# Stage 1: copying the last tile's products before, not after, the second chunk pair's rounding and sums

## The diff under test

In stage 1 two calls move. On ScalarE, in pair 1 of each tile, the copy of the last tile's products out of PSUM (`m_out1`, and for the first tile `y_out1`) comes before the two rounding squares of that pair (`raw_high1`) where it came after them. On VectorE, in pair 1 of each tile from the second on, `m_back1` comes before the pair's sums and low parts (`seven_sums1`) where it came after them. No instruction is added or taken away, and the waits in each function stay with it.

```diff
@@ seven_pair (ScalarE) @@
                 if p not in DVE_SQUARES:
                     act.activation(bank[(2 * p + 1) % BANKS][:, :], act_out[:, 1, :], ACT.Square).then_inc(second_squared, 1)
-                raw_high1(s, n, slot)
                 if p == 1 and known(t, 2):
                     y_out1()
                 elif p == 1:
                     m_out1(t - 1)
+                raw_high1(s, n, slot)
                 if p == 5:
                     row_copy(t - 1)
@@ tile1 (VectorE) @@
                 for p in range(PAIRS1):
-                    seven_sums1(t, p)
                     if p == 1 and not known(t, 2):
                         m_back1(t - 1)
+                    seven_sums1(t, p)
                     if p == 6:
                         reciprocal(t - 1)
                     sums_low(F1 * t + 2 * p, p % 2)
```

## What the kernel has to compute

```python
def _attn_ref(q, k, v, tau):
    qn = q / (np.linalg.norm(q, axis=1, keepdims=True) + 1e-06)
    kn = k / (np.linalg.norm(k, axis=1, keepdims=True) + 1e-06)
    s = kn.transpose(0, 2, 1) @ qn / tau
    s = s - s.max(-1, keepdims=True)
    a = np.exp(s)
    a /= a.sum(-1, keepdims=True) + 1e-09
    return (v @ a).astype(np.float32)

def _moe_ref(x, w_in, w_out):                       # w_in 256 x 2048, w_out 2048 x 256
    h = np.maximum(x @ w_in, 0.0)
    return (h * h @ w_out).astype(np.float32)

def _moe2_ref(x, w_gate, w_val, w_out, rms_g):      # d_ff 1536
    rms = np.sqrt(np.mean(x * x, axis=-1, keepdims=True) + 1e-06)
    xn = x / rms * rms_g
    g = xn @ w_gate
    silu = g * (1.0 / (1.0 + np.exp(-g)))
    val = xn @ w_val
    return (silu * val @ w_out).astype(np.float32)
```

## Where the time went without the edit

| | before |
|---|---|
| time, median of 3 | 1136.11 us (1135.2 to 1136.48) |
| profiled execution, time / span | 1133.9 / 1132.1 us |
| TensorE matmul busy | 1123.4 us (99%) |
| VectorE busy | 847.4 us (75%) |
| ScalarE busy | 698.8 us (62%) |
| GpSimd busy | 335.4 us (30%) |
| busy from 400 to 500 us (stage 1): PE / DVE / ACT / POOL | 99.38 / 87.09 / 84.97 / 44.21 us |
| granted TensorE clock | 1.00 |

### One profiled run, no edit

The page is one execution under the profiler, slowest core; times in us unless marked ns, Lnnn a source line. Parts: engine busy times, 40 slices in busy tenths (PEclk is TensorE's granted clock), DMA queues, the critical chain, the costliest instruction groups (busy, mean ns, idle before and its releaser), DMA issues.

```text
span 1132.1 us, 18835 instructions
## 1 busy us (share of the span) xinstructions
PE 1123.4 (99%) x6510; PEld 1003.1 (89%) x6510; DVE 847.4 (75%) x1372; ACT 698.8 (62%) x1116; POOL 335.4 (30%) x289
## 2 busy tenths in 40 slices
PE   9999999999999999999999999999999999999998
PEld 8899888988999889999888888888888888888898
DVE  6887888888888888888866666666667676676753
ACT  6776888788888788888745444343444444444433
POOL 0041474574343343343362010102101021010120
PEclk9999999999999999999999999999999999999999
DMA  9610111121110110111120100000000000100000
GB/s 364 253 48 1 33 55 56 30 66 57 29 38 29 30 37 28 28 38 29 29 103 29 56 19 20 19 19 20 33 21 19 19 19 19 37 19 14 19 11 24
DMA packets 26451, 51.45 MB, mean 45 GB/s; under 512 B 5496, under 2 KB 7696, under 8 KB 26000
## 3 DMA queue, kind: packets, MB, share of 16 engines
q1 hardware_dynamic: 25808, 50.09, 13.2%
q10 hardware_dynamic: 576, 0.52, 0.1%
HBM read 38.23 MB, written 12.37 MB: 45 GB/s over the span
## 4 chain that ended last, share of the span: by engine, by line
PE 78%; DVE 10%; ACT 7%; issue 4%; DMA 1%; ACTq 0%; DVEq 0%; SPq 0%; POOL 0%; POOLq 0%
PE bank L1121 16%; PE bank L1122 16%; PE bank L1123 16%; PE y_psum L1264 8%; PE y_psum L1266 8%; PE y_psum L1265 8%; PE bank L1128 2%; DVE right_lo L1013 2%; ACT right_hi L622 2%; DVE right_sum L966 1%; PE y_psum L1121 1%; PE y_psum L1123 1%; PE y_psum L1122 1%; DVE right_sum L964 1%; DVE right_sum L962 1%
## 5 line engine op out<-in xcount | busy, mean ns | idle before, releaser
L1013 DVE TENSOR_TENSOR right_lo<-right_sum,right_hi 128x1024 fp32r<-128x1024 f32 x148 | 198.9, 1344 | 50.4 <-ACT right_hi L622 26.8
L1097 DVE TENSOR_TENSOR right_raw<-bank,act_out 128x512 f32<-128x512 f32 x120 | 82.8, 691 | 126.8 <-PE bank L1123 124.6
L1264 PE MATMUL y_psum<-right_hi,left_hi 128*128 128x256 f32 x592 | 167.9, 284 | 4.2 <-DVE m_copy L976 4.2
L1265 PE MATMUL y_psum<-right_lo,left_hi 128*128 128x256 f32 x592 | 167.5, 283 | 0.0
L1266 PE MATMUL y_psum<-right_hi,left_lo 128*128 128x256 f32 x592 | 167.5, 283 | 0.0
L1121 PE MATMUL bank<-x_hi,w_hi 128*128 128x512 f32 (+1 forms) x384 | 148.8, 388 | 0.0
L1122 PE MATMUL bank<-x_lo,w_hi 128*128 128x512 f32 (+1 forms) x384 | 148.7, 387 | 0.0
L1123 PE MATMUL bank<-x_hi,w_lo 128*128 128x512 f32 (+1 forms) x384 | 147.7, 385 | 0.0
L800 ACT ACTIVATE act_out<-bank 128x512 f32<-128x512 f32 x120 | 71.3, 595 | 119.2 <-PE bank L1123 119.2
L426 POOL TENSOR_TENSOR x_lo<-x_raw,x_hi 128x512 fp32r<-128x512 f32 (+1 forms) x48 | 63.3, 1340 | 247.5 <-ACT x_hi L579 246.3
L622 ACT ACTIVATE right_hi<-right_sum 128x1024 fp32r<-128x1024 f32 x88 | 93.4, 1061 | 53.6 <-DVE right_sum L966 52.1
(11 more groups left out here) (165 smaller groups left out, 2625.4 us busy)
## 6 DMA issues: line engine op xcount, KB each, us to landing
x_raw<-vT SPq DMA_DIRECT2D x11, 512.0 KB, 3.7
normalised_x<-y SPq DMA_DIRECT2D x11, 512.0 KB, 2.7
x_raw<-normalised_x SPq DMA_DIRECT2D x11, 512.0 KB, 3.7
outT<-y SPq DMA_DIRECT2D x11, 512.0 KB, 2.7
qk_raw<-q SPq DMA_DIRECT2D x9, 512.0 KB, 9.0
qk_raw<-k SPq DMA_DIRECT2D x9, 512.0 KB, 10.3
rinv<-norm_row SPq DMA_DIRECT2D x11, 256.0 KB, 4.3
win_raw<-w_in SPq DMA_DIRECT2D x4, 512.0 KB, 11.3
```

Source lines behind the costliest of these rows:

```text
L1013: dve.tensor_tensor(right_lo[:, slot, RAW:, :], right_sum[:, slot, :, :], f32(right_hi[:, slot, RAW:, :]), ALU.subtract).then_inc(hidden_l ...
L1097: dve.tensor_tensor(raw, halves(bank[2 * k + 1][:, :]), halves(act_out[:, k, :]), ALU.mult).then_inc(hidden_done, 1)
L1264: pe.matmul(out, left[0], right[0], start=start, stop=False, skip_group_check=True)
L1265: pe.matmul(out, left[0], right[1], start=False, stop=False, skip_group_check=True)
```

## Timing with the edit

The edit cost 1.0% of the run time.

The kernel takes 1147.39 us (median of four runs, 1147.03 to 1147.92) against 1135.95 us for the kernel before, run beside it. The ratio is 1.0104, with a 95% interval of 1.0092 to 1.0116: the change makes the kernel 11.4 us slower.

The account below looks back on a forecast made before the run. TensorE was taken to bound stage 1, busy 99% of the span. Late tiles' 5 to 7 us plus 6 us for weight-splitting tiles minus 4.2 us gave about 8 us, some more for carried delays: 1145 us, range 1138.5 to 1153 us.

Parts of the forecast that it names:

- The waits that the change removes: Stage 1, tile edge: TensorE's five waits for VectorE's copy of the last tile's products, 4.2 us in all, should go.
- The late tiles: Sums begin 2.9 us later against 2.2 us slack at pair 3; TensorE stalls 0.6 to 0.9 us in about eight tiles.
- The credit for the removed waits: Stage 1: TensorE's removed waits for VectorE's copy were taken off the predicted cost in full, minus 4.2 us.
- the three tiles that split weights: Stage 1: the sums shift about 2.3 us, the elementwise engines have no slack; about 2 us per tile, 6 us together.
- the allowance for carried delays: Stage 1: some more time, given no separate size, where a delay carries into the next tile.
- The other side: Elementwise engines catch up before pair 3, only the waits fall away: 1132 us; faster by over 0.2% given 8%.

## Afterwards

### Why the prediction was right in its main line, and where it was not

The prediction was 1145 us (1138.5 to 1153), 84% for slower; the time is 1147.4 us. The cost was put at about 8 us, somewhat more for a delay that carries over, and is 11.4 us.

**The main cause.** The slowdown comes from putting VectorE's copy of the last tile's products ahead of its sums for the second pair. The sums need nothing of that copy, but an engine takes its instructions in order, so they now wait until TensorE has finished the last tile's products and GpSimd its normalising, and then for the copy itself. With only this move made the kernel took 1147.2 us, 11.7 us more than before; with only ScalarE's move it took 1138.4 us, 2.9 us more. And with both copies early, but VectorE's put behind its second sum, where it meets next to no wait, the kernel took 1141.4 us, and 1147.4 us once the wait alone was put back ahead of the first sum. Of 11.8 us, 5.9 us are thus the wait; the other 5.9 us come from ScalarE's move and the copy's work ahead of the remaining sums, in shares that no run separates. On top of VectorE's move ScalarE's adds nothing (1147.2 us without it, 1147.4 us with it). By the Trainium skill, "PSUM — Partial Sum Buffer", Engine vs sequencer instructions, the queues of ScalarE, VectorE and GpSimd are strictly first in, first out; the trace agrees, since the first sum starts behind the copy in the order of the program (copy at 495.48 us, sum at 496.35 us) though ScalarE's ReLU, which it reads, had ended at 493.58 us.

**The waits that the change removes.** It was said that TensorE's 4.2 us of waits for VectorE's copy would go. They did: the changed kernel has none. But TensorE now waits 10.3 us in 14 places for the low part of a pair's first chunk, and the 4.2 us did not come off the time, as is shown below.

**The late tiles.** It was said that the sums start 2.9 us later, that the slack in pair 3 is 2.2 us, and that TensorE stalls 0.6 to 0.9 us in each of about eight late tiles, 5 to 7 us. In the late tile at 480 to 540 us the sums start 2.86 us later, TensorE's wait in pair 3 is 0.60 us, and the tile takes 43.2 us instead of 42.3 us. The mechanism held. The number of tiles did not: seven come behind those that split weights, not eight. The first of them grew by 1.9 us, with a wait of 1.23 us in pair 3, and the other six by 5.75 us together, with waits of 0.60 to 1.16 us, so the seven grew by 7.65 us. One detail was off too. It follows from the prediction's times that VectorE stands idle for some 2 us at each copy, but it stands idle 0.24 us (0.51 us at most in a late tile whose copy waits for TensorE). The two elementwise engines no longer run ahead of TensorE, so they reach the copy late, and the lost lead does not show as idle time of VectorE.

**The credit for the removed waits: the term that was mis-sized.** It was said that the three tiles that split weights cost about 2 us each, 6 us, and that the 4.2 us of removed waits come off the sum. Of these waits 2.9 us lie in those three tiles (1.27, 0.95 and 0.68 us), so their net cost was put at about 3 us. They grew by 5.5 us (1.6, 2.3 and 1.6 us). The cost of some 2 us a tile was about right; the credit was not. The removed waits brought nothing there, because TensorE did not set the pace, though the prediction had it bound all of stage 1. A loop through the other engines did: the copies, the elementwise work up to pair 3, ScalarE's squares, the sums, the row's trip through memory, GpSimd's normalising, the next copies. In the second of these tiles the part from the squares to the next copy keeps its length, and the part ahead of the squares takes the whole delay:

| kernel, a tile that splits weights | copy to squares | copy to next copy |
|---|---|---|
| before | 9.07 us | 43.22 us |
| both early, VectorE's copy behind its second sum | 9.91 us | 44.03 us |
| the change | 11.27 us | 45.53 us |

The difference of the two columns is 34.1 to 34.3 us in all three. So this tile lost 2.3 us, although TensorE's wait of 0.95 us in it was gone. The sign was there before the change: ScalarE's copy waited 0.43 us and 0.15 us for GpSimd's normalising. This account of the loop is read from the traces; no run took the waits away alone. Nor is the second part of fixed length in every tile: in the third it took 34.2 us before and takes 33.0 us after, and why is open.

**What luck there was.** Without the credit the prediction's terms add up to 11 to 13 us, and the kernel lost 11.4 us. With it they gave about 8 us, and a tile too many and the allowance for carried delays made up for a part of it. The range held both.

**The other side.** The strongest case for a faster kernel was that the elementwise engines catch up before pair 3. They do not: the shift is 2.85 us at pair 3, as at pair 1.

What is open: how much of the late tiles' loss would go if pair 3 were lighter. With the squares moved behind the rounding the change cost 13.4 us, but ScalarE then waited 1.80 us for GpSimd in pair 4, which hides the answer.

### What to carry to other kernels

A copy that ends a tile waits for the last thing of that tile; put ahead of work that is ready, it turns an engine's lead into zero, and the whole chain behind it starts late. Before moving such a copy forward, compare when its input is complete with when the work behind it starts today, and that difference plus the copy's length with the slack at the tightest pair. Removed waits of the busiest engine count as gain only in stretches where that engine sets the pace: look for what the copies themselves wait for, and whether that closes a loop.

### What the runs showed of the hardware

A short wait of TensorE costs more than the waits view says. The timeline after, where a wait of 0.60 us is recorded:

```profile
510.82 0.28 PE L1265 MATMUL y_psum<-right_lo,wo_hi 128*128 128x256 f32 x1
510.94 0.28 PE L1266 MATMUL y_psum<-right_hi,wo_lo 128*128 128x256 f32 x1
511.81 0.50 PE L1121 MATMUL bank<-x_hi,w_hi 128*128 128x512 f32 x1 [0.60 <-DVE right_lo L968]
512.15 0.39 PE L1122 MATMUL bank<-x_lo,w_hi 128*128 128x512 f32 x1
512.38 0.39 PE L1123 MATMUL bank<-x_hi,w_lo 128*128 128x512 f32 x1
```

The records of matmuls overlap: one of 0.28 us is followed by the next after 0.12 us. The wait is counted from the end of a record, but the matmul at 511.81 starts 0.87 us after the one before it instead of 0.12 us. It has a record of 0.50 us, where its neighbours have 0.39 us, and the next follows after 0.34 us instead of 0.23 us. That is 0.86 us lost in all, as much as the tile grew (0.87 us). Recorded waits are therefore a poor measure of what a change costs. Between the first and the last copy stage 1 grew by 13.1 us in the traces (from 427.0 to 440.2 us), and the recorded waits only from 4.2 to 10.3 us. Counted from start to start, what lies above the usual distance (0.12 us after a matmul of 256 columns, 0.23 us after one of 512; excesses of over 0.05 us) adds up to 5.4 us before and 17.3 us after, 11.9 us more.

The first addition with which GpSimd combines the products, 128x256, takes 1.60 us beside VectorE's subtraction of two SBUF tensors (1.49 to 1.65 us in ten tiles), and 0.74 us when VectorE reads one of its inputs from PSUM. The timeline before:

```profile
145.63 1.21 DVE L1013 TENSOR_TENSOR right_lo<-right_sum,right_hi 128x1024 fp32r<-128x1024 f32 x1
...
145.85 1.60 POOL L484 TENSOR_TENSOR m_copy<-m_copy 128x256 f32<-128x256 f32 x1 [5.77 <-DVE m_copy L976]
```

and the timeline after:

```profile
143.56 0.69 DVE L959 SCALAR_TENSOR_TENSOR bank<-bank,act_out 128x512 f32<-128x512 f32 x1
...
143.66 0.74 POOL L484 TENSOR_TENSOR m_copy<-m_copy 128x256 f32<-128x256 f32 x1 [2.86 <-DMA normalised_x<-y]
...
146.78 1.44 DVE L1013 TENSOR_TENSOR right_lo<-right_sum,right_hi 128x1024 fp32r<-128x1024 f32 x1 [0.35 <-ACT right_hi L622]
...
147.10 2.27 POOL L491 TENSOR_TENSOR y<-m_copy 128x512 f32<-128x512 f32 x1
```

The change did not free GpSimd of the collision but moved it: in eight of ten tiles one of the combination's later additions now meets the subtraction and takes 2.15 to 2.34 us instead of 1.30 us. Neither delayed ScalarE's squares, which need the combined result. After the change they start well behind its end (149.37 against 153.06 us). Before, they start right at its end (151.44 against 151.48 us), but 0.32 us behind the start of ScalarE's instruction ahead of them, and after the change it is 0.33 us, so they were not held up there either. By the Trainium skill, "SBUF — State Buffer", Terms, VectorE and GpSimd arbitrate for a shared pair of ports that is held for a whole instruction while the other engine blocks; these rows agree: the addition at 145.85 us is 0.86 us longer where 0.99 us of the subtraction were left when it started, and the one at 147.10 us is 0.98 us longer where 1.12 us were left.
